# The first pass of a fused linear-attention, routed-attention and MLP kernel: two projection groups moved into the opening, later fetches of the wide weights, and a new order at three places of every pass

## The diff under test

The first pass has its own order of projection groups, `FIRST_GROUPS`. Its first two groups move into the opening: one behind the last `lscores`, one behind the last `y`. They use PSUM banks 0 and 1, and their waits are rewritten: three chunks of `xt` suffice for the first groups. On GpSimd the scaling of q comes before the loads of v, gate and wo; these three loads change order; the splits of raw weights go q, k, v, o; the three pieces of `w_ch1` are fetched behind the split of k, those of `w_ch2` behind the first wide split; and four wide splits stand ahead of the mixture, two in it. In all passes a `weights` step moves from the end of its tile to the next tile, behind that tile's first normalisation step; the last `mult` goes ahead of `up 2`; and the two halves of the first `down` wait for `ont_mul` separately.

```diff
+    EARLY = 2
+    FIRST_GROUPS = [(0, 0, 0), (1, 0, 0), (0, 1, 0), (0, 0, 1), (1, 0, 1), (1, 1, 0), (0, 1, 1), (1, 1, 1)]
...
+        if first and n < EARLY:
+            return n
         return B_PROJ[n % 4] if n < V_FROM else (B_AV, B_ON)[n % 2]
...
-        MIXTURE += norm[0]
+        MIXTURE += norm[0] + weights
+        weights = []
...
-            MIXTURE.append(("weights", n // 4))
+            weights = [("weights", n // 4)]
+    MIXTURE += weights
...
+    OPENING = list(LINEAR_ALONE)
+    for n, behind in ((0, ("lscores", NC - 1)), (1, ("y", NC - 1))):
+        OPENING.insert(OPENING.index(behind) + 1, ("project", n))
...
-        order += [("up", 1), ("share", PAIRS - 1), ("up", 2), ("mult", PAIRS - 1)]
+        order += [("up", 1), ("share", PAIRS - 1), ("mult", PAIRS - 1), ("up", 2)]
...
             load_raw(pool, raw_k, wk, "raw_k")
+            pool.wait_ge(s["raw_q"], IN_RAW)
+            g.tensor_scalar(raw_q, raw_q, SCALE, None, ALU.mult).then_inc(s["raw_scaled"], 1)
+            load_raw(pool, raw_v, wv, "raw_v")
+            load_raw(pool, raw_v, w_gate, "raw_gate")
             pool.dma_start(raw_o, wo.rearrange("e h d -> (e h) d").rearrange("(t p) d -> p t d", p=P))\
                 .then_inc(s["raw_o"], 16)
...
-            pool.wait_ge(s["kT_done"], NC // 2)
-            for i in range(len(PIECES)):
-                fetch(i)
...
             raw_low(RAW_K, wqk_s[:, 1, :, :, :], raw_k)
+            for i in range(W_1):
+                fetch(i)
+            raw_low(RAW_V, wvg_s, raw_v)
             raw_low(RAW_O, wo_s, raw_o)
-            raw_low(RAW_V, wvg_s, raw_v)
-            for i in range(W_1):
+            split(0)
+            for i in range(W_1, len(PIECES)):
+                fetch(i)
+            for i in range(1, W_1 + 1):
                 split(i)
-            later = {("weights", n): (W_1 + n,) for n in range(len(PIECES) - W_1)}
+            later = {("weights", n): (W_1 + 1 + n,) for n in range(len(PIECES) - W_1 - 1)}
...
-                if (step, c) == ("y", 3):
+                if (step, c) == ("y", 2):
                     (ScalarE's high parts of q and k)
...
-                    if n == 0:
+                    if b == 0 and n == 0:
+                        pe.wait_ge(s["raw_split"], RAW_K)
+                        pe.wait_ge(s["xt_lo"], NC // NG)
+                        pe.wait_ge(s["kq_done"], NC)
+                    elif b == 0 and n == 3:
+                        pe.wait_ge(s["xt_lo"], NC)
...
-                        pe.wait_ge(s["ont_mul"], b * PAIRS + PAIRS)
...
                     for t in range(2):
+                        if m == 0:
+                            pe.wait_ge(s["ont_mul"], b * PAIRS + PAIRS - 1 + t)
```

More of the change, by code:

```diff
@@ L79, in group_at @@
     def group_at(n, first):
-        qk_groups = QK_GROUPS
+        qk_groups = FIRST_GROUPS if first else QK_GROUPS
         return qk_groups[n] if n < V_FROM else (2, n - V_FROM, 0)
@@ L162, in build_program @@
     NORM_FROM, NORM_THIN = 2 * E + 6, 4 * E + 3
-    x = 0
+    x, weights = 0, []
     for n in range(TILES):
@@ L198, in build_program, with mixture_of @@
     TAIL = NORM
+    OPENING = list(LINEAR_ALONE)
+    for n, behind in ((0, ("lscores", NC - 1)), (1, ("y", NC - 1))):
+        OPENING.insert(OPENING.index(behind) + 1, ("project", n))
+    assert MIXTURE[:EARLY] == [("project", n) for n in range(EARLY)]
+    def mixture_of(b):
+        return MIXTURE[EARLY:] if b == 0 else MIXTURE
     def spread(steps):
@@ L260, in build_program @@
             raw_k = raw[:, 768:1536].rearrange("p (t c) -> p t c", t=KD)
-            raw_v = raw[:, 4 * T:4 * T + KD * VG].rearrange("p (t c) -> p t c", t=KD)
-            raw_o = raw[:, 4000:4000 + EP * DM].rearrange("p (t c) -> p t c", t=EP)
+            raw_v = raw[:, 4 * T + GT:7 * T + GT].rearrange("p (t c) -> p t c", t=KD)[:, :, 0:VG]
+            raw_o = raw[:, 2 * T + GT:4 * T + GT].rearrange("p (t c) -> p t c", t=EP)[:, :, 0:DM]
         qk = sb("qk", [P, 2, E, T], fp32r)
@@ L367, in build_program @@
         W_1 = KD
-        RAW_Q, RAW_K, RAW_O, RAW_V = range(1, 5)
+        RAW_Q, RAW_K, RAW_V, RAW_O = range(1, 5)
         IN_RAW, IN_GATE = 16 * (H + E), 16 * (H + 1)
@@ L681, in mlp @@
                     a.activation(hid(m)[:, HI, :], bank(B_UP[m % 2], MT), ACT.Relu).then_inc(s["hid_hi"], 1)
-            for step, c in LINEAR_ALONE:
+            for step, c in OPENING:
                 linear(step, c, 0, ALONE)
-                if (step, c) == ("y", 3):
+                mixture(step, c, 0)
+                if (step, c) == ("y", 2):
                     act.wait_ge(s["raw_scaled"], 1)
@@ L690, in _ @@
                     copy(wqk_s[:, 1, HI, :, :], raw_k).then_inc(s["raw_hi"], 1)
+                elif (step, c) == ("y", 3):
+                    act.wait_ge(s["raw_v"], IN_RAW)
+                    act.wait_ge(s["raw_gate"], IN_GATE)
+                    copy(wvg_s[:, HI, :, :], raw_v).then_inc(s["raw_hi"], 1)
                 elif (step, c) == ("y", 4):
@@ L693, in _ @@
                     copy(wo_s[:, HI, :, :], raw_o).then_inc(s["raw_hi"], 1)
-                    act.wait_ge(s["raw_v"], IN_RAW)
-                    act.wait_ge(s["raw_gate"], IN_GATE)
-                    copy(wvg_s[:, HI, :, :], raw_v).then_inc(s["raw_hi"], 1)
             def body(b, last):
-                for step, n in MIXTURE:
+                for step, n in mixture_of(b):
                     mixture(step, n, b)
@@ L1004, in mixture @@
                     w, x, tg = group_at(n, b == 0)
-                    if n == 0:
+                    if b == 0 and n == 0:
[4 more added lines that the diff above has]
+                        pe.wait_ge(s["xt_lo"], NC)
+                    elif b == 0 and n == 4:
+                        pe.wait_ge(s["raw_split"], RAW_V)
+                    elif b == 0 and n == 6:
+                        pe.wait_ge(s["raw_split"], RAW_O)
+                    elif n == 0:
                         pe.wait_ge(s["xt_lo"], b * NC + NC)
-                        pe.wait_ge(s["raw_split"], RAW_K)
                     elif n == 2:
-                        pe.wait_ge(s["raw_split"], RAW_V)
                         pe.wait_ge(s["fin_done"], b * NC + 1)
-                    elif n >= 4:
+                    if n >= 4:
                         pe.wait_ge(s["proj_lo"], b * PROJ + (n - 3 if n < V_FROM else n - 1))
```

## The program it belongs to

```python
# 1. linear attention, 4 batches, 8 heads, 768 steps, head size 48
for t in range(S):
    state = alpha[:, :, t, :, None] * state + einsum('bhd,bhe->bhde', k[:, :, t], v[:, :, t])
    y[:, :, t] = einsum('bhd,bhde->bhe', q[:, :, t], state)
x = y as (batch, 768, 384)
# 2. four attention experts (head size 64), two of them weighted in for each token
for e in range(4):
    q, k, v = x @ wq[e], x @ wk[e], x @ wv[e]
    a = softmax(causal(q @ k.T / 8))
    out += weight_of_token_for(e) * (a @ v @ wo[e])     # weights: softmax of the two largest of x @ w_gate
# 3. normalisation and a wide MLP, 384 -> 1536 -> 384
xn = (out - mean) / sqrt(var + 1e-6) * g_ln
result = out + relu(xn @ w_ch1) @ w_ch2
```

## The kernel as it stood

| quantity | value |
|---|---|
| median of 3 runs | 761.39 us |
| profiled execution, its own time | 760.64 us |
| its span | 759.0 us |
| TensorE busy | 716.5 us (94%) |
| VectorE busy | 428.4 us (56%) |
| ScalarE busy | 257.6 us (34%) |
| GpSimd busy | 134.6 us (18%) |
| TensorE's part of the chain that ended last | 77% |

### Profiler output for the unedited kernel

The page is one execution under the profiler, slowest core; times in us unless marked ns, Lnnn a source line. Parts: engine busy times, 40 slices in busy tenths (PEclk is TensorE's granted clock), DMA queues, the critical chain, the costliest instruction groups (busy, mean ns, idle before and its releaser), DMA issues.

```text
span 759.0 us, 15841 instructions
## 1 busy us (share of the span) xinstructions
PE 716.5 (94%) x6320; PEld 637.4 (84%) x6320; DVE 428.4 (56%) x1093; ACT 257.6 (34%) x661; POOL 134.6 (18%) x192
## 2 busy tenths in 40 slices
PE   6779978999999999899999999989999999989998
PEld 5559856999898976899999996789989898679998
DVE  6975636366655666447566466635665566644222
ACT  1125644222111665322211366522212156532111
POOL 6969172010000012100000001201000000220000
PEclk9999999999999999999999999999999999999999
DMA  9997000016353300003453510000533030000000
GB/s 142 168 305 137 1 1 1 1 30 78 59 86 48 102 1 1 1 1 65 68 80 43 105 42 2 1 2 22 84 44 64 2 104 1 2 1 1 22 22 21
DMA packets 120135, 37.20 MB, mean 49 GB/s; under 512 B 114896, under 2 KB 115680, under 8 KB 120064
## 3 DMA queue, kind: packets, MB, share of 16 engines
q1 hardware_dynamic: 116320, 26.36, 22.4%
q0 software_dynamic: 3744, 9.85, 4.3%
HBM read 25.17 MB, written 4.72 MB: 39 GB/s over the span
## 4 chain that ended last, share of the span: by engine, by line
PE 77%; DVE 8%; issue 3%; ACT 3%; POOL 2%; DMA 1%; SPq 0%; DVEq 0%; POOLq 0%
PE psum L1113 21%; PE psum L1126 19%; PE psum L1017 5%; PE psum L1071 5%; PE psum L1088 4%; PE psum L1054 3%; PE psum L957 3%; PE psum L1037 3%; PE psum L1020 2%; PE psum L973 2%; PE psum L937 2%; PE psum L1039 2%; DVE nm L834 2%; PE psum L1097 1%; PE psum L985 1%
## 5 line engine op out<-in xcount | busy, mean ns | idle before, releaser
L1126 PE MATMUL psum<-w,qk 128*128 128x384 f32 x864 | 179.1, 344 | 7.3 <-DVE osum L856 6.7
L1113 PE MATMUL psum<-qk,w 128*128 128x256 f32 x1296 | 184.9, 287 | 0.0
L1113 PEld LDWEIGHTS psum<-qk,w 128*128 128x128 f32 x1296 | 168.2, 188 | 3.7 <-issue 1.9
L1126 PEld LDWEIGHTS psum<-w,qk 128*128 128x128 f32 x864 | 145.0, 188 | 11.6 <-DVE qk L884 7.5
L884 DVE SCALAR_TENSOR_TENSOR qk<-psum,qk 128x256 fp32r<-128x256 f32 x144 | 60.7, 422 | 154.5 <-ACT qk L681 154.5
L681 ACT ACTIVATE qk<-psum 128x256 fp32r<-128x256 f32 x144 | 55.2, 383 | 238.1 <-PE psum L1113 238.1
L834 DVE TENSOR_REDUCE nm<-psum 128x1 f32<-128x640 f32 (+2 forms) x96 | 59.5, 620 | 30.7 <-PE psum L1042 29.8
L649 ACT ACTIVATE px<-psum,nm 128x640 f32<-128x640 f32 (+2 forms) x96 | 60.8, 633 | 33.3 <-DVE nm L834 32.9
L717 DVE TENSOR_TENSOR qk<-psum,qk 64x384 fp32r<-64x384 f32 (+1 forms) x88 | 48.9, 556 | 35.8 <-ACT qk L605 34.4
L605 ACT ACTIVATE qk<-psum 64x384 fp32r<-64x384 f32 (+1 forms) x88 | 42.9, 488 | 51.7 <-PE psum L1017 34.0
L590 POOL DMA_DIRECT2D out_dram<-x x18 | 10.0, 556 | 259.0 <-DVE x L891 258.6
(11 more groups left out here) (125 smaller groups left out, 969.3 us busy)
## 6 DMA issues: line engine op xcount, KB each, us to landing
q_swap<-qk SPq DMA_DIRECT2D x32, 192.0 KB, 3.2
ld<-in_alpha_dram SPq DMA_DIRECT2D x24, 192.0 KB, 3.2
ld<-in_q_dram SPq DMA_DIRECT2D x24, 192.0 KB, 4.0
ld<-in_k_dram SPq DMA_DIRECT2D x24, 192.0 KB, 4.6
w_in<-in_moe_w_ch_dram POOLq DMA_DIRECT2D x6, 768.0 KB, 10.4
out_dram<-x POOLq DMA_DIRECT2D x18, 192.0 KB, 2.2
ldv<-in_v_dram SPq DMA_DIRECT2D x24, 96.0 KB, 4.3
ldv<-in_v_dram SPq DMA_DIRECT2D x24, 64.0 KB, 3.7
```

The lines of the kernel that those rows point to most:

```text
L1113: ins = mm(bank(B_UP[m % 2], MT), w1[:, wa, kt, f * P:(f + 1) * P], xnt[:, xa, kt, c0:c0 + MT], start=kt == 0 and wa == xa == HI, stop=kt ...
L1126: ins = mm(bank(B_ACC[t], DM), hid(m)[:, ha, t * P:(t + 1) * P], w2[:, wa, f, :], start=f == 0 and ha == wa == HI, stop=f == FT - 1 and wa ...
```

## Expected

TensorE, busy for 94% of the span, was taken to bound the kernel, so its waits count. 6.7 + 3 + 5.5 - 2 = 13 us gave 748, taken as 749 us for an unseen new wait; range 744 to 755.

## Timing with the edit

New time over old: 0.9848, so faster.

The changed kernel takes 751.66 us (median; 751.53 to 752.09) against 763.01 us of the kernel before in the same comparison (a fourth run of it, 765.99 us, moved its median up from 761.39): a ratio of 0.9848, 95% interval 0.9806 to 0.9889. The profiled execution has a span of 749.9 us against 759.0. Both profiles, and the later comparisons in which the kernel before took 761.61 and 761.69 us, agree on a gain of 9 to 11 us.

What follows compares the result with a forecast made beforehand.

Steps and rivals of the forecast that it cites:

- The four waits of `down`: Every pass: the first `down` no longer waits for both weighted outputs; four waits of 1.7 us, 6.7 us in all, go.
- The `weights` step behind `xn`: Every pass: 1.0 us of the `xn` transposes' 6.4 us wait goes, about 3 us over four passes.
- case for the other side: Swap lands 8 us late, TensorE restarts slow, `weights` costs 1.5 us a pass: 14 us, 762 us; chance of slower 0.03.
- The split ahead of the mixture: First pass: one split fewer before the first `wo`; its 4.4 us wait and 1.5 us slow clock go, about 5.5 us.
- The early projections: Opening: they gain little; TensorE reaches the first scores about 3 us before the swapped q and waits.
- The fetches beside the swap: First pass: the second half of the wide weights, fetched while TensorE waits, may slow the swap; a loss of 2 us counted.

## Review

### Why the prediction was right

The prediction was 749 us in a range of 744 to 755, a gain of 12 us; 751.66 us were measured, a gain of 11.4 us in that comparison (763.01 to 751.66). The main cause of the gain is that TensorE lost three kinds of waits. Each was tried alone in the kernel before: `down` waiting for the last weighted output in parts, with the product made earlier, 8.4 us; one split of wide weights ahead of the mixture, 7.4 us; the `weights` step behind `xn`, 2.5 us. Together they are 18.3 us. The change also moved three fetches beside the swap of q (the transfers that make the exchanged copy of q for the first scores), and that move alone made the kernel before 7.3 us slower. The difference of these is 11.0 us. The change measured 11.4 us in its own comparison, and 10.0 against the 761.6 to 761.7 us that the four were compared with. Each of the four carries an uncertainty of 1.5 to 2.7 us, so the sum fits, but would not show another effect of a microsecond or two. The rest of the change, the order of loads and splits in the opening and the early projections, was not tried alone.

What this adds up to by place: 7.7 of the 9.1 us between the profiled executions come in the three later passes, where only the order of `weights`, of the last product and of `down` differs. In the first pass the split ahead of the mixture (7.4 us won) and the collision with the swap (7.3 us lost) about cancel.

- The four waits of `down`, sized at 6.7 us from four waits of 1.7: right, and a little small. Alone it measured 8.4 us, and 1.9 to 2.3 us a pass in the trace. The wait goes altogether: with this alone TensorE began `down` at the moment at which VectorE began the last output, 0.41 us long, and its second half did not wait either.
- The `weights` step behind `xn`, sized at 3 us: right, 2.5 us measured, though the interval reaches from 0.1 to 3.9. The longest wait of a pass, about 1 us, goes, and about 0.4 us a pass comes back at `wo`, which now waits for GpSimd; the prediction's case for the other side had 1.5.
- The split ahead of the mixture, sized at 5.5 us, wait and slow clock together: right. The stretch from the first scores to the first `down` shrank by 6.0 us when only this was done. In the changed kernel it shrank by 6.8 us with the three gains in it and the slow restart behind the swap against them.
- The early projections (two of the eight projection groups moved into the opening) win little, with a wait of about 3 us for the swap: right. The swap, not TensorE, sets the first scores. With the fetches out of the way, TensorE still waited 2.8 us for it and began the scores 13.1 us after the opening's last `y`, against 13.7 in the kernel before. What the forecast put no price on is the clock behind that wait: it was granted 0.52 for 3.3 us, and the next tile's scores came 1.5 us late. So by the traces the early projections may cost about a microsecond; that was not tried alone.
- The fetches beside the swap, counted as a loss of 2 us: this is the term that was mis-sized. The prediction named the collision ("may slow the swap") and put a swap 8 us late only into its case for the other side. That part of the case nearly came true: the swap's transfer went from 4.20 to 10.95 us after the last issue, TensorE waited 10.7 us, and at a granted clock of 0.53 it restarted some 1.5 us slow. The collision alone measured 7.3 us, and with the fetches moved away the changed kernel ran in 747.44 or 746.66 us, 4 to 5 us faster, with the slow restart still there. That the sum came out close is in part luck: the collision cost 5.3 us more than forecast, and the waits of `down` and the split brought 3.6 us more.

The size could have been had from the profile of the kernel before: the three transfers move 2.36 MB, the fullest of its 40 slices moved 305 GB/s, so that an estimate is 7.7 us for them alone, and the first wide split, behind which they were to be issued, ended at 62.80 us there, with the swap issued at 62.73:

```profile
59.29 3.51 POOL L535 TENSOR_TENSOR w<-w_in,w 128x1536 fp32r<-128x1536 f32 x1
...
62.73 8.74 SPq L417 DMA_DIRECT2D q_swap<-qk  x8
```

The Trainium skill, page "DMA: Bandwidth & Descriptors", section "Queues, rings and completion order", says that a DMA engine takes turns, packet by packet, between the queues that have work for it. The trace fits this as far as it goes: fetches and swap came over two queues, the DMA share from 64 to 74 us was 1.04, and the swap landed at 74.30 us. The single turns are not shown.

What is left open is how much of the swap's loss can be had back. With the fetches moved, the opening itself came 2.2 and 4.4 us later in the profiled executions. One VectorE instruction in it took longer beside GpSimd's work. The moved fetches stand behind that point in GpSimd's program, so that no order of the program explains it; with one profiled execution of each kernel, chance of timing and some other effect of the move can't be told apart.

### What to carry to other kernels

A wait for several results in front of a block of work is worth splitting when its first part needs fewer of them; here that was the largest single gain, with no work removed. Before a transfer is moved to a "later, idle" place, look at which small transfer on the critical path is in flight there: 2.4 MB of weights, the first of them needed 15 us later, held up 0.8 MB that were needed at once. And starting work early wins little where a transfer, not the engine, sets the next step.

### What the runs showed of the hardware that was not expected

VectorE instructions that read two operands from SBUF can stand still beside GpSimd. The product of the state, 0.42 us undisturbed, took 4.76 us in one kernel and ended 0.29 us behind two GpSimd subtractions in a row; a gate comparison of 0.18 us took 1.97 us and ended 0.04 us behind a GpSimd split. It need not last through two: in the kernel before, the same product took 1.41 us and ended at 46.18 us, 0.28 us behind the first of two subtractions. Instructions with one operand in PSUM showed nothing of the kind: in the changed kernel two subtractions of projection results took 1.12 us together beside a GpSimd split of 3.51 us, and one alone, later, 0.55 us. The Trainium skill, page "SBUF — State Buffer", section "SBUF: two separate sides", states that VectorE and GpSimd share a pair of SBUF ports as an exclusive lock, which the one that starts first holds for a whole instruction, and that VectorE needs it for two SBUF inputs against a GpSimd instruction that reads SBUF. The comparison of 1.97 us agrees. The product of 4.76 us agrees only in part: it began 0.86 us before the first subtraction, while GpSimd was issuing a transfer, and still got through only after both. And in the changed kernel the same product took 1.59 us while GpSimd did nothing but issue three transfers:

```profile
42.44 1.68 POOL L519 DMA_DIRECT2D w_in<-in_moe_w_ch_dram  x3
42.64 1.59 DVE L786 TENSOR_TENSOR state<-state,p_end 128x256 f32<-128x256 f32 x1
```

What holds VectorE beside such issues was not tried.

So the opening's length can depend on where GpSimd's work falls: behind the product of 4.76 us TensorE waited 4.51 us. The opening's last `y` group began anywhere from 53.41 to 57.84 us in the profiled executions, in kernels of which three (the changed one and the two with the fetches moved) do the same work up to that point.
